# Split copies of the turned probabilities, the head order of the first pair, and dense groups between the last attention steps

## What was changed

The second unit of each tile is copied to `pt` by VectorE instead of ScalarE, with a semaphore for each half. In the first pair the order of tiles is head 0 of both chunks, then head 1 of both; its value products move from tile 7 to tile 10 and from tile 1 to tile 2 of the second pair. Behind the eleventh tile of the last pair stands the first group of the dense layer's first product, then the turns of the last tile, then the second group, then the last value products. The rounding of `x` is shifted to fit. The diff is cut to its core.

```diff
 PV_STEPS = {7: (0, 0, 6), 1: (1, 0, 6)}
+FIRST_PV_STEPS = {10: (0, 0, 6)}
+SECOND_PV_STEPS = {7: (0, 0, 6), 2: (1, 0, 6)}
 BACK_PARTS = ((0, 2), (2, 3))
...
 OFF_LIST = 4096.0
-X_AT = {(0, 1): (1, (0, 1)), (0, 2): (1, (2, 3)), (1, 1): (2, (0, 1)), (1, 2): (2, (2, 3))}
-FIRST_X_TILES = {3: 0, 5: 1, 8: 2, 10: 3}
+X_AT = {(0, 2): (1, (0, 1)), (0, 3): (1, (2, 3)), (1, 1): (2, (0, 1)), (1, 2): (2, (2, 3))}
+FIRST_X_TILES = {3: 0, 5: 1, 7: 2, 9: 3}
 SECOND_SPLITS = 5
...
-def head_tile(tt):
-    c, r = divmod(tt, TILES_PER_CHUNK)
-    z, j = divmod(r, CHUNK_TILES)
+def head_tile(tt, first):
+    group, j = divmod(tt, CHUNK_TILES)
+    z, c = divmod(group, 2) if first else (group % 2, group // 2)
     return c, z, CHUNK_TILES * c + j
+def last_tile(c, first):
+    return 8 + CHUNK_TILES * c if first else TILES_PER_CHUNK * (c + 1) - 1
...
         units_done = sem("units_done")
-        units_kept = sem("units_kept")
+        units_kept = [sem(f"units_kept{h}") for h in range(2)]
         pv_done = sem("pv_done")
...
                     act.wait_ge(units_done, tile_unit(i - 1, tt + TILES_PER_PAIR - 2, 1) + 1)
-                c, r = divmod(tt, TILES_PER_CHUNK)
+                c, head, j = head_tile(tt, first)
+                r = CHUNK_TILES * head + j % CHUNK_TILES
                 nc.scalar.activation(probs[z][:, :], score_bank(z), ACT.Exp, bias=neg_max[:, z:z + 1],
...
-            def keep_units(i, tt, first):
-                c, z, j = head_tile(tt)
+            def keep_unit(i, tt, first):
+                c, z, j = head_tile(tt, first)
                 if tt % TILES_PER_CHUNK == 0 and not first:
...
                 q = P * (j % CHUNK_TILES)
-                for h in range(2):
-                    act.wait_ge(units_done, tile_unit(i, tt, h) + 1)
-                    nc.scalar.activation(pt[c][z][:, 3 * h:3 * h + 3, q:q + P],
-                                         unit(tt, h).rearrange("p (k q) -> p k q", k=3),
-                                         ACT.Copy).then_inc(units_kept, 1)
+                act.wait_ge(units_done, tile_unit(i, tt, 0) + 1)
+                nc.scalar.activation(pt[c][z][:, 0:3, q:q + P], unit(tt, 0).rearrange("p (k q) -> p k q", k=3),
+                                     ACT.Copy).then_inc(units_kept[0], 1)
...
-            def pair(i, first, last):
+            def pair(i, first, second, last):
                 for tt in range(TILES_PER_PAIR):
                     exp(i, tt, first)
+                    if second and tt == 0:
+                        keep_oT(0, 0, True)
                     if tt > 0:
-                        keep_units(i, tt - 1, first)
+                        keep_unit(i, tt - 1, first)
                     elif not first:
-                        keep_units(i - 1, TILES_PER_PAIR - 1, False)
+                        keep_unit(i - 1, TILES_PER_PAIR - 1, second)
                     if tt in OT_TILES:
...
                         if c == 0:
-                            keep_oT(i, c, first)
+                            if not first:
+                                keep_oT(i, c, False)
                         elif not first:
-                            keep_oT(i - 1, c, False)
+                            keep_oT(i - 1, c, second)
                     if last and tt in FIRST_X_TILES:
...
-            pair(0, True, False)
-            pair(1, False, False)
+            pair(0, True, False, False)
+            pair(1, False, True, False)
             with act.Fori(2, PAIRS - 1) as i:
-                pair(i, False, False)
-            pair(PAIRS - 1, False, True)
-            keep_units(PAIRS - 1, TILES_PER_PAIR - 1, False)
-            keep_oT(PAIRS - 1, 1, False)
+                pair(i, False, False, False)
+            pair(PAIRS - 1, False, False, True)
+            keep_unit(PAIRS - 1, TILES_PER_PAIR - 1, False)
...
                         affine(f - 1)
+                        if first and (c, f) == (0, 1):
+                            keep_oT(PAIRS - 1, 1, False)
                         if first and (c, f) in X_AT:
...
-            def add_eps(i, c):
-                v_.wait_ge(exp_done, i * TILES_PER_PAIR + TILES_PER_CHUNK * (c + 1))
+            def keep_unit(i, tt, first):
+                c, z, j = head_tile(tt, first)
+                if tt % TILES_PER_CHUNK == 0 and not first:
+                    v_.wait_ge(pv_done, i * CHUNKS_PER_PAIR + (c - 1))
+                q = P * (j % CHUNK_TILES)
+                v_.wait_ge(units_done, tile_unit(i, tt, 1) + 1)
+                nc.vector.tensor_copy(pt[c][z][:, 3:6, q:q + P],
+                                      unit(tt, 1).rearrange("p (k q) -> p k q", k=3)).then_inc(units_kept[1], 1)
+            def add_eps(i, c, first):
+                v_.wait_ge(exp_done, i * TILES_PER_PAIR + last_tile(c, first) + 1)
                 nc.vector.tensor_reduce(row_eps[:, c, :], row_sum[:, c, :, :], AX, ALU.add).then_inc(eps_done, 1)
...
-            def pair(i, first, last_):
+            def pair(i, first, second, last_):
+                known = 9 if first else 7
                 for tt in range(TILES_PER_PAIR):
...
                         tile_max(i + 1, 0, False, False)
-                    if tt == 7:
-                        add_eps(i, 0)
+                    if tt > 0:
+                        keep_unit(i, tt - 1, first)
+                    elif not first:
+                        keep_unit(i - 1, TILES_PER_PAIR - 1, second)
+                    if tt == known:
+                        add_eps(i, 0, first)
                     elif tt == 1 and not first:
-                        add_eps(i - 1, 1)
-                    if tt == 8:
+                        add_eps(i - 1, 1, second)
+                    if tt == known + 1:
                         invert(i, 0)
...
                         invert(i - 1, 1)
-                    if tt == 9:
+                    if tt == known + 2:
                         widen_inv(i, 0)
...
             tile_max(0, 0, True, False)
-            pair(0, True, False)
+            pair(0, True, False, False)
             for i in range(1, PAIRS - 1):
-                pair(i, False, False)
-            pair(PAIRS - 1, False, True)
-            add_eps(PAIRS - 1, 1)
+                pair(i, False, i == 1, False)
+            pair(PAIRS - 1, False, False, True)
+            keep_unit(PAIRS - 1, TILES_PER_PAIR - 1, False)
+            add_eps(PAIRS - 1, 1, False)
             invert(PAIRS - 1, 1)
             widen_inv(PAIRS - 1, 1)
-            for c in range(CHUNKS_PER_PAIR):
-                v_.wait_ge(last_back, c + 1)
-                v_.wait_ge(oT_done, (PAIRS - 1) * CHUNKS_PER_PAIR + (c + 1))
-                keep_x(PAIRS - 1, c, 0, CHUNK_TILES, ps[:, 4 + c, 0:CHUNK])
+            def keep_last_x():
+                for c in range(CHUNKS_PER_PAIR):
+                    v_.wait_ge(last_back, c + 1)
+                    v_.wait_ge(oT_done, (PAIRS - 1) * CHUNKS_PER_PAIR + (c + 1))
+                    keep_x(PAIRS - 1, c, 0, CHUNK_TILES, ps[:, 4 + c, 0:CHUNK])
...
                         split_g(f - 1)
+                        if first and (c, f) == (0, 1):
+                            keep_last_x()
                         if first and (c, f) in X_AT:
...
-                c, z, j = head_tile(tt)
+                c, z, j = head_tile(tt, first)
                 if not (first and tt < 2):
...
                 if not (first and 2 * tt + h < RING):
-                    pe.wait_ge(units_kept, tile_unit(i, tt, h) - (RING - 1))
+                    pe.wait_ge(units_kept[1 - h], i * TILES_PER_PAIR + (tt if h else tt - 1))
                 for u in range(3):
...
-                    pe.wait_ge(units_kept, tile_unit(i, TILES_PER_CHUNK * (c + 1) - 1, 1) + 1)
+                    for h in range(2):
+                        pe.wait_ge(units_kept[h], i * TILES_PER_PAIR + last_tile(c, first) + 1)
                     pe.wait_ge(v_in[i % 2], 32 * (i // 2 + 1))
...
-            def pair(i, first, last_):
-                for tt in range(TILES_PER_PAIR):
+            def pair(i, first, second, last_):
+                steps = FIRST_PV_STEPS if first else SECOND_PV_STEPS if second else PV_STEPS
+                for tt in range(TILES_PER_PAIR - last_):
                     if tt < TILES_PER_PAIR - 2:
...
                         turn_probs(i, tt, h, first)
-                    if tt in PV_STEPS:
-                        c, begin, end = PV_STEPS[tt]
+                    if tt in steps:
+                        c, begin, end = steps[tt]
                         if c == 0:
                             times_v(i, c, begin, end, first)
-                        elif not first:
-                            times_v(i - 1, c, begin, end, False)
+                        else:
+                            times_v(i - 1, c, begin, end, second)
...
             pe.wait_ge(ident_in, 16)
-            pair(0, True, False)
+            pair(0, True, False, False)
             for i in range(1, PAIRS - 1):
```

(19 more changed lines are left out.)

## The computation

```python
# attention: 2 batches, 8 heads, 768 rows, head_dim 64
mask = q_bucket[:, :, :, None] == k_bucket[:, :, None, :]
scores = np.where(mask, scale * np.matmul(q, k.transpose(0, 1, 3, 2)), -1000000000.0)
attn = np.exp(scores - np.max(scores, axis=-1, keepdims=True))
attn = attn / (np.sum(attn, axis=-1, keepdims=True) + 1e-09)
x = np.matmul(attn, v)                    # -> (1536 tokens, 512)
r = np.maximum(x @ w_in, 0.0)             # dense layer, 512 -> 2048 -> 512
x = (s * (r * r) + b) @ w_out
# then a routed layer: 8 experts, one for each token, gate * relu(x @ w1[e]) @ w2[e]
```

## The kernel as it stood

| what | value |
|---|---|
| time, median of 3 runs | 716.77 us (716.5 to 717.42) |
| profiled execution: its own time, its span | 716.63 us, 714.7 us |
| TensorE, VectorE, ScalarE, GpSimd busy | 96%, 48%, 44%, 33% |
| granted TensorE clock, whole span | 0.99 |
| the same from 44 to 48, and from 48 to 52 us | 0.59, 0.56 |
| row maximum on VectorE (L1045), 96 of them | mean 948 ns |
| exponential on ScalarE (L749), 96 of them | mean 917 ns |
| TensorE's scores waiting for an exponential, 38 to 262 us | 4.6 us in 16 waits |

### Its profile

The page is one execution under the profiler, slowest core; times in us unless marked ns, Lnnn a source line. Parts: engine busy times, 40 slices in busy tenths (PEclk is TensorE's granted clock), DMA queues, the critical chain, the costliest instruction groups (busy, mean ns, idle before and its releaser), DMA issues.

```text
span 714.7 us, 10793 instructions
## 1 busy us (share of the span) xinstructions
PE 684.8 (96%) x3646; PEld 525.1 (73%) x3646; DVE 346.0 (48%) x613; ACT 316.3 (44%) x628; POOL 238.7 (33%) x236
## 2 busy tenths in 40 slices
PE   6879999999999989999999999999999999999995
PEld 2646666666767658888888888888886788888884
DVE  6536455564655436558446643564287711233110
ACT  5647667776777733421212221124145222343221
POOL 4486647456476310017004400620000222112121
PEclk9989999999999999999999999999999999999998
DMA  9833032140321300001100300001135551101111
GB/s 294 246 90 111 1 111 64 48 111 1 111 93 48 118 2 0 1 0 60 60 0 1 117 0 0 0 1 60 59 133 177 173 196 44 46 30 45 32 59 49
DMA packets 22223, 49.93 MB, mean 70 GB/s; under 512 B 3288, under 2 KB 5720, under 8 KB 22168
## 3 DMA queue, kind: packets, MB, share of 16 engines
q1 hardware_dynamic: 19184, 41.07, 17.9%
q0 software_dynamic: 2480, 7.87, 3.4%
q10 hardware_dynamic: 504, 0.29, 0.1%
HBM read 42.92 MB, written 6.55 MB: 69 GB/s over the span
## 4 chain that ended last, share of the span: by engine, by line
PE 81%; ACT 6%; issue 4%; SPq 3%; POOL 2%; DMA 2%; DVE 1%; ACTq 0%; POOLq 0%
PE ps L1541 8%; PE ps L1504 7%; PE ps L1637 6%; PE ps L1671 6%; PE ps L1638 6%; PE ps L1672 6%; PE ps L1639 6%; PE ps L1673 6%; PE ps L1527 4%; PE ps L1731 3%; PE ps L1733 3%; PE ps L1732 3%; PE ps L1766 3%; PE ps L1764 3%; PE ps L1765 3%
## 5 line engine op out<-in xcount | busy, mean ns | idle before, releaser
L761 ACT ACTIVATE pt<-ps 128x384 f32<-128x384 f32 x192 | 84.7, 501 | 68.9 <-PE ps L1527 68.7
L816 ACT ACTIVATE relu<-ps 128x512 f32<-128x512 f32 x48 | 28.7, 598 | 168.5 <-PE ps L1639 168.5
L1045 DVE TENSOR_REDUCE neg_max<-ps 128x1 f32<-128x768 f32 x96 | 91.0, 948 | 8.4 <-PE ps L1504 8.4
L749 ACT ACTIVATE probs<-ps,neg_max 128x768 f32<-128x768 f32 x96 | 88.0, 917 | 3.8 <-DVE neg_max L1045 3.3
L1527 PE MATMUL ps<-cst,probs 128*128 128x128 f32 x576 | 80.9, 277 | 1.5 <-ACT probs L749 1.5
L1637 PE MATMUL ps<-xt_hi,wi_hi 128*128 128x512 f32 x192 | 75.6, 394 | 0.0
L1671 PE MATMUL ps<-wo_hi,g_hi 128*128 128x512 f32 x192 | 74.9, 390 | 0.0
L1639 PE MATMUL ps<-xt_hi,wi_lo 128*128 128x512 f32 x192 | 74.9, 390 | 0.0
L1673 PE MATMUL ps<-wo_hi,g_lo 128*128 128x512 f32 x192 | 74.8, 390 | 0.0
L1638 PE MATMUL ps<-xt_lo,wi_hi 128*128 128x512 f32 x192 | 74.8, 390 | 0.0
L1672 PE MATMUL ps<-wo_lo,g_hi 128*128 128x512 f32 x192 | 74.8, 390 | 0.0
(11 more groups left out here) (203 smaller groups left out, 1293.9 us busy)
## 6 DMA issues: line engine op xcount, KB each, us to landing
w_raw<-w SPq DMA_DIRECT2D x16, 512.0 KB, 6.6
raw_q<-qT SPq DMA_DIRECT2D x30, 192.0 KB, 4.1
raw_k<-kT SPq DMA_DIRECT2D x29, 192.0 KB, 3.5
wi_raw<-w_in SPq DMA_DIRECT2D x4, 1024.0 KB, 5.1
wo_raw<-w_out SPq DMA_DIRECT2D x4, 1024.0 KB, 5.4
pair_raw<-kT SPq DMA_DIRECT2D x8, 384.0 KB, 10.5
pair_raw<-qT SPq DMA_DIRECT2D x8, 384.0 KB, 9.0
v_sb<-v SPq DMA_DIRECT2D x16, 192.0 KB, 2.5
```

The lines of the kernel that those rows point to most:

```text
L749: nc.scalar.activation(probs[z][:, :], score_bank(z), ACT.Exp, bias=neg_max[:, z:z + 1], accum_out=row_sum[:, c, r, 0:1]).then_inc(exp_don ...
L761: nc.scalar.activation(pt[c][z][:, 3 * h:3 * h + 3, q:q + P], unit(tt, h).rearrange("p (k q) -> p k q", k=3), ACT.Copy).then_inc(units_kep ...
L1045: nc.vector.tensor_reduce(neg_max[:, z:z + 1], score_bank(z), AX, ALU.max, negate=True).then_inc(max_done, 1)
```

## Forecast, written ahead of the run

The prediction took TensorE, busy 96% of the span, to bound the kernel, so only its waits count. It summed 716.8 + 4.1 (first pair) - 2.4 (end of attention) + 0.5 (middle) = 719.0 us, range 714.0 to 722.0.

## Timing with the edit

The edit cost 0.79% of the run time.

| what | before | changed |
|---|---|---|
| time, median of 5 runs each | 716.55 us (716.20 to 717.42) | 721.93 us (720.45 to 724.76) |
| profiled execution: its own time, its span | 716.63 us, 714.7 us | 720.45 us, 718.6 us |
| TensorE, VectorE, ScalarE busy | 96%, 48%, 44% | 95%, 54%, 40% |

The ratio is 1.0079, interval 1.0052 to 1.0105: slower by 5.4 us of median. The profiled execution is the quickest of the changed kernel's five; by the spans it loses 3.9 us. Measured once more on another occasion, the changed kernel took 722.92 us against 718.88 us, a ratio of 1.0054 (1.0029 to 1.0078), 4.0 us. That kernel's medians lie between 716.55 and 718.88 us from one set of runs to another, so kernels of different sets are compared by their ratios to it.

A forecast was written before the change was run, and what follows sets the result against it.

The forecast's parts named there:

- Main cause: First pair: pair 1's scores start no earlier, and pair 0's value products slip behind that wait, plus 4.1 us.
- Middle: Tiles of the pairs: half the copies go to VectorE, one limit exchanged for another; minus 2 to plus 3, likeliest plus 0.5 us.
- End of attention: Last tiles of attention: dense groups cover TensorE's waits there, minus 2.4 us.
- all three waits: End of attention, TensorE: 1.23 us for the last exponential, 0.97 for the last copy, 0.26 at the tile before.
- The other side: Middle: ScalarE alone set it, scores stop waiting for exponentials, 5 to 8 us won, about 712 us; faster had chance 0.27.

## Review

### Why the forecast of 719.0 us had the direction and the main cause, and missed the size

**Main cause, right.** The kernel got slower, 721.93 against 716.55 us, because a saved wait fell in front of a longer one. The new head order removed a wait of 3.85 us at 17 to 21 us. But pair 1's first scores need GpSimd's splits and masks, and that chain starts when a load lands (28.85 us before, 28.49 changed) and takes 18.2 us. TensorE idled 12.32 us there instead of 4.12, and the first pair's value products (4.1 us), which had run before the stall, were behind it. The forecast put this at plus 4.1 us. The stretch from GpSimd's start to the next pair's first value products grew by 4.1 us (46.07 against 41.96), by 4.5 in a second profile of the same kernel and in one with the head order alone. With the products moved one tile forward, in front of the stall, the kernel took 717.58 us, a ratio of 0.9972 to the kernel before. With the load issued earlier it took 719.04 us, a ratio of 1.0009.

**Middle, the step that failed.** The forecast said that VectorE would replace ScalarE as the limit of a tile and gave plus 0.5 us in a range from minus 2 to plus 3. The mechanism was right, the size was plus 1.63 us (178.10 against 176.47 us between the value products of pair 1 and those of the last pair). The same 1.63 appeared with the split alone and vanished with ScalarE copying both halves. The step that failed is the comparison of VectorE's mask, maximum and copy, 1.8 to 1.9 us, with a tile period of 1.7 to 1.9 us: two ranges that overlap, from which plus 0.5 was taken without a sum over a pair. In the trace VectorE is busy for 21.9 us of a pair. A pair took 29.56 us before, and 8.2 us of that are the two groups of value products, during most of which VectorE stands still (7.7 us of idle time in a pair). By this estimate 21.4 us were left for it, half a microsecond less than its work, and the pair grew to 29.96 us. The forecast's sum for a tile had a mask in it, where the trace has six in the twelve tiles of a pair, and had none of some twelve small operations in each pair, 3.8 us by their records (the row sums' inverse and its widening among them). ScalarE stood idle 36.3 us in front of exponentials instead of 3.8, 35.6 of it for VectorE's maximum, and TensorE's scores waited 7.1 us for exponentials instead of 4.6. With two thirds of VectorE's copy left out the cost of a pair fell from 0.39 to 0.12 us, so its work is most of what binds; the rest is open.

**End of attention, over-counted.** The forecast took off all three waits, minus 2.4 us. The dense groups alone gave 2.07 us there (147.63 against 149.70), the changed kernel 1.31. With them alone a wait of 0.68 us for an exponential stayed; with the split, the first dense group waited 0.91 us for the last `xt_lo`, which VectorE makes behind its copy. The forecast treated the parts as independent, and they share VectorE: this term was over-counted by 1.1 us, as much as the middle was under-counted.

**The sum.** Corrected, the profile gives plus 4.1, plus 1.6, minus 1.3: 4.4 us, less 0.4 for a load that landed earlier and 0.1 at the end, 3.9 us, and 5.0 in a second profile of the changed kernel. The forecast's plus 2.2 us is about half of that. The median said 5.4 us the first time and 4.0 the second, each with an interval of about 2 us to either side. What lies between 3.9 and 5.4 is not attributed. The first comparison was probably, and this is not shown, lucky for the kernel before: its five runs took 717.42 us at most, while in later sets 22 of its 102 runs had a whole-run clock of 0.985 or less and took 720.13 to 724.63 us. Three sources of spread were seen: GpSimd's start on pair 1, which waits for the load, lay between 27.9 and 31.7 us in the profiles with the load at its old place, and what is behind moves with it; two profiles had a stretch at 1.2 GHz at the end of attention (1.7 and 2.7 us lost); and two of fifteen had one near 545 us, where TensorE had no gap (about 4 us lost).

**The other side, ruled out.** The rival was that ScalarE alone set the middle, with 5 to 8 us to win. That was more than there was: the scores' waits for exponentials came to 4.6 us in 16 waits. ScalarE did get free, and used it to wait for VectorE. Only the last pair got shorter, 28.71 against 29.43 us.

On the cost of the copy, the page "VectorE: DVE Perf Modes" of the Trainium skill (section "Why PSUM operands drop a tier") says that an fp32 operand in PSUM leaves VectorE in its basic mode. No run here has the copy in another mode to test that. What the traces show is that the change of engine gained nothing: for 128x384 from PSUM VectorE took 548 ns, ScalarE 485. VectorE's copy of 128x128 took 281 ns, so each further column costs about 1.04 ns.

### What to carry to other kernels

Before work is moved up on the engine that bounds the kernel, look up when its next wait can end at the earliest: if that is set by a chain that starts at a load, time saved in front of it is lost, and work that slips behind it is paid in full. First shorten the chain, then reorder: with GpSimd's masks placed before its second split, the load issued earlier, the head order in two pairs, the dense groups and one copier, the same kernel took 706.93 us, 0.9847 of the kernel before. Count the load on the engine that takes work over for one whole period of the loop, with all small operations, and set it against the time that the period leaves it: not tile by tile in rough ranges, and not as a share of the span.

### What the runs showed of the hardware

TensorE's clock fell to its low level (granted 0.50, 1.2 GHz) behind idle stretches much shorter than the stall, but not each time. After waits of 1.24 and 1.02 us at the end of attention the 24 value products took 5.79 us in one execution, after 1.46 and 0.69 us 6.76 us in another, and after nearly the same waits, 1.23 and 0.97 us, 4.09 us in the profile of the kernel before. With 0.92 us of idle time in front of them the scores of pair 1 ran at 2.4 GHz; with 2.25 us they did too, and the turns of probabilities behind them fell to 1.2 GHz. The page "TensorE: Matmul & The Clock Gate" of the Trainium skill (section "HAM oscillation — how this bites in real kernels") describes such drops behind long waits of TensorE for loads. The traces agree behind the long stall (after 12.32 us of idle time the granted clock was 0.50 from 46 to 50 us), show drops behind much shorter waits too, and show that the same wait need not bring one each time.

The clock also fell with TensorE without a gap. In two of fifteen profiled executions it was 0.50 and 0.55 from 545 to 550 us, behind some 5 us of turns of 128x128 blocks and products of 8 columns, and four matmuls of 128x512 took 3.76 and 3.45 us instead of 1.96. The same work stands in the other thirteen without a drop.
